# The bonus diagonal of an RWKV-style attention, moved from GpSimd and VectorE to TensorE

**Profiler page.** The page is one execution under the profiler, slowest core; times in us unless marked ns, Lnnn a source line. Parts: engine busy times, 40 slices in busy tenths (PEclk is TensorE's granted clock), DMA queues, the critical chain, the costliest instruction groups (busy, mean ns, idle before and its releaser), DMA issues.

```text
span 811.3 us, 25011 instructions
## 1 busy us (share of the span) xinstructions
PE 719.4 (89%) x10051; PEld 634.1 (78%) x10052; DVE 472.3 (58%) x841; ACT 299.9 (37%) x574; POOL 344.2 (42%) x362
## 2 busy tenths in 40 slices
PE   2888999999999997999989607999999999999993
PEld 2677887888878886888878506987899988899993
DVE  5967888887888887888874560364253446400000
ACT  4223343332423333343244303444444444444441
POOL 5620333315334154542152212555555556655552
PEclk9997999999999999999999957999999999999997
DMA  8430403314062140512000274243336343111100
GB/s 320 159 139 2 140 22 139 112 48 159 23 215 101 61 159 2 203 61 95 23 2 21 93 241 144 70 152 115 116 107 182 125 126 113 36 39 44 38 20 10
DMA packets 30903, 80.62 MB, mean 99 GB/s; under 512 B 3738, under 2 KB 14277, under 8 KB 29280
## 3 DMA queue, kind: packets, MB, share of 16 engines
q1 hardware_dynamic: 24608, 62.55, 22.8%
q0 software_dynamic: 5632, 15.99, 6.0%
q10 hardware_dynamic: 576, 0.79, 0.3%
HBM read 68.08 MB, written 12.62 MB: 99 GB/s over the span
## 4 chain that ended last, share of the span: by engine, by line
PE 64%; DVE 12%; issue 11%; DMA 5%; POOL 3%; ACT 3%; POOLq 1%; SPq 1%; DVEq 0%; ACTq 0%
PE PH L1275 13%; PE PL L1297 12%; PE PH L1100 10%; PE PL L1012 7%; PE PM L1133 6%; PE PL L1044 3%; PE PL L1283 2%; DMA RAW<-in_w 2%; DVE RKW L518 2%; DVE NMAX L574 2%; DVE T L525 2%; DVE HE L585 2%; PE PL L1028 2%; PE PL L1072 1%; PE PM L1059 1%
## 5 line engine op out<-in xcount | busy, mean ns | idle before, releaser
L1275 PE MATMUL PH<-WB,XT 128*128 x558 | 140.5, 405 | 3.2 <-POOL XT L430 3.2
L1297 PE MATMUL PL<-WB,LNT 128*128 x744 | 139.1, 343 | 4.2 <-POOL LNT L438 2.4
L1297 PEld LDWEIGHTS PL<-WB,LNT 128*128 128x128 f32 x744 | 129.9, 190 | 5.7 <-issue 5.7
L1100 PE MATMUL PH<-WB,XT 128*128 128x512 f32 x432 | 118.5, 420 | 15.9 <-DVE XT L567 15.8
L1275 PEld LDWEIGHTS PH<-WB,XT 128*128 128x128 f32 x558 | 104.2, 191 | 27.2 <-issue 3.8
L751 DVE CAST WB<-RAW 128x512 fp32r<-128x512 f32 x84 | 47.0, 573 | 132.0 <-PE PH L1275 78.0
L1133 PE MATMUL PM<-WB,LNT 128*128 128x394 f32 x576 | 112.2, 347 | 1.7 <-DVE LNT L597 1.7
L1100 PEld LDWEIGHTS PH<-WB,XT 128*128 128x128 f32 x432 | 81.3, 197 | 37.7 <-DVE XT L567 20.9
L438 POOL TENSOR_TENSOR LNT<-HE,LNT 128x512 fp32r<-128x512 f32 x62 | 82.6, 1351 | 60.0 <-ACT HE L974 59.9
L1133 PEld LDWEIGHTS PM<-WB,LNT 128*128 128x128 f32 x576 | 102.9, 188 | 3.8 <-issue 1.3
L1012 PEld LDWEIGHTS PL<-RKW 48*64 48x64 f32 x4608 | 78.9, 142 | 34.2 <-issue 19.9
(11 more groups left out here) (154 smaller groups left out, 983.5 us busy)
## 6 DMA issues: line engine op xcount, KB each, us to landing
RAW<-in_w SPq DMA_DIRECT2D x32, 768.0 KB, 4.7
RKW<-in_rkw SPq DMA_DIRECT2D x12, 1024.0 KB, 5.1
RAW<-in_rk_rows SPq DMA_DIRECT2D x12, 768.0 KB, 4.4
RKW<-xs POOLq DMA_DIRECT2D x33, 193.0 KB, 2.7
RKW<-in_rkw SPq DMA_DIRECT2D x12, 512.0 KB, 6.1
V<-in_v SPq DMA_DIRECT2D x12, 384.0 KB, 6.6
RKW<-in_w_in SPq DMA_DIRECT2D x1, 1536.0 KB, 9.7
RAW<-in_w_out SPq DMA_DIRECT2D x1, 1536.0 KB, 15.9
```

Of the source, the lines that this page charges most:

```text
L1100: last = nc.tensor.matmul(PH[:, 512 * half:512 * half + 512], XT[m % 2][x][:, k * P:(k + 1) * P], WIN[w][:, k, 512 * half:512 * half + 512 ...
L1275: last = nc.tensor.matmul(PH[:, 512 * half:512 * half + 512], XST[x][:, k * P:(k + 1) * P], WB[:, bass.ds(off + (w * WSZ + k * F + 512 * h ...
L1297: last = nc.tensor.matmul(PL[:, F + 512 * par:F + 512 * par + DM], HRT[x][:, k * P:(k + 1) * P], WB[:, bass.ds(off + ((2 + w) * WSZ + k * ...
```

**Old kernel.**

| | before |
|---|---|
| time, median of 3 runs | 821.32 us (815.92 to 822.81) |
| time of the profiled execution | 812.96 us |
| span of the profiled execution | 811.3 us |
| TensorE matmul busy | 719.4 us, 89% |
| VectorE busy | 472.3 us, 58% |
| GpSimd busy | 344.2 us, 42% |
| ScalarE busy | 299.9 us, 37% |
| chain that ended last: TensorE, VectorE, issue | 64%, 12%, 11% |
| HBM read | 68.08 MB |

**Task.**

```python
for t in range(S):                                   # S = 768, D = 48, 4 batches, 8 heads
    cur = np.einsum('bhd,bhe->bhde', u[None] * kt, vt)
    y[:, :, t] = np.einsum('bhd,bhde->bhe', rt, state + cur)
    state = wt[:, :, :, None] * state + np.einsum('bhd,bhe->bhde', kt, vt)
```

**Patch.** The second copy of r and k in token order (`rk_rows`) and the tile for the sums are gone. `u` comes as one column per pair of heads, in the layout in which r and k lie for the levels. r times u is formed in that layout (`scaled_r`: by VectorE for group 0, by GpSimd for the others). TensorE multiplies it with k, 64 x 64 per head and batch (`diagonal` of TensorE), into the same PSUM banks that the levels use (PH for group 0), and VectorE copies the diagonal into A under the identity mask (`diagonal` of VectorE). The diagonal of a group is now the first thing written into its A; the rest of A is zeroed once at the start.

```diff
-        RKR = RAW[:, WSZ:WSZ + 4 * DM].rearrange("p (r x) -> p r x", r=2)
-        U = RAW[:, WSZ + 4 * DM:WSZ + 5 * DM]
+        RU = RAW[:, WSZ:WSZ + W]
+        U = sb("U", [P, HP])
...
+        def diag_bank(g):
+
+            return PL[:, 0:W] if g else PH[:, :]
...
 # SyncE: load_rows(g), 0.77 MB a group, is gone from its stream
 # GpSimd, at the start of step g, for group g + 1:
-            def product(g):
...
-            def diagonal(g):
...
+            def scaled_r(g):
+
+                pool.wait_ge(rk_in[g % 2], 16 * (g // 2 + 1))
+                pool.wait_ge(s["diag_done"], g)
+                nc.gpsimd.tensor_tensor(RU.rearrange("p (q x) -> p q x", q=HP), RKW[g % 2][:, 0, :].rearrange("p (q x) -> p q x", q=HP),
+                                        U[:, :].unsqueeze(2).to_broadcast([P, HP, B * C]), ALU.mult).then_inc(s["ru_ready"], 1)
...
 # VectorE
-            def bonus(g):
...
+            def diagonal(g):
+
+                dve.wait_ge(s["diag_done"], g + 1)
...
+                    dve.wait_ge(s["y_done"], g - 1)
                 fence(dve)
-                nc.vector.copy_predicated(A[0][:, :, :], IDJ[:, :].bitcast(u32).unsqueeze(1).to_broadcast([P, 2 * H, C]),
-                                          A[1][:, :, :]).then_inc(s["diag_merged"], 1)
+                nc.vector.copy_predicated(A[g % 2][:, :, :],
+                                          IDJ[:, :].bitcast(u32).unsqueeze(1).to_broadcast([P, 2 * H, C]),
+                                          diag_bank(g).rearrange("p (x t) -> p x t", t=C)).then_inc(s["diag_copied"], 1)
...
                 if l == 0:
+                    dve.wait_ge(s["diag_copied"], g + 1)
...
+            scaled_r()
+            diagonal(0)
             for g in range(NG + 2):
...
-                if 1 <= g < NG - 1:
-                    bonus(g + 1)
...
                     decay(g, 5)
                     scores(g, 5)
                     pyramid(g, 5)
+                if g + 1 < NG:
+                    diagonal(g + 1)
                 if here:
                     solu(t1)
...
 # TensorE
             def levels(g, l):
...
+                if l == 0 and g:
+                    pe.wait_ge(s["diag_copied"], g + 1)
...
+            def diagonal(g):
+
+                if g == 0:
+                    pe.wait_ge(rk_in[0], 16)
+                else:
+                    pe.wait_ge(rk_in[g % 2], 16 * (g // 2 + 1))
+                    pe.wait_ge(s["lev_copied"], g * LV)
+                pe.wait_ge(s["ru_ready"], g + 1)
+                for pr in range(2):
+                    for q in range(HP):
+                        at = (pr * HP + q) * C
+                        for hh, j in ((0, 0), (1, 1), (0, 1), (1, 0)):
+                            b = q * B + 2 * pr + j
+                            last = nc.tensor.matmul(diag_bank(g)[cols(j), 512 * hh + at:512 * hh + at + C], lane(g, 1, hh, q, 2 * pr + j),
+                                                    RU[rows(hh), b * C:(b + 1) * C], start=True, stop=True)
+                last.then_inc(s["diag_done"], 1)
...
+            diagonal(0)
             for g in range(NG + 2):
...
                 if now:
                     levels(g, 5)
...
+                if g + 1 < NG:
+                    diagonal(g + 1)
                 if here:
                     down(t0, 0)
                     down(t0, 1)
```

More of the change, by code:

```diff
@@ L35, in view, with build @@
     return bass.AP(tensor=x.tensor, offset=x.offset + at, ap=[list(x.ap[0])] + [list(d) for d in dims])
-def build(nc, rkw, rk_rows, v, u_rows, w_in, g_ln, w_out, w_gate, w1, w2, out):
+def build(nc, rkw, v, u_cols, w_in, g_ln, w_out, w_gate, w1, w2, out):
     f32, f32r, bf16, i32, u32 = mybir.dt.float32, mybir.dt.float32r, mybir.dt.bfloat16, mybir.dt.int32, mybir.dt.uint32
@@ L56, in build @@
         T = [None] + [sb(f"T{l}", [G, W >> l]) for l in range(1, LV + 1)]
-        C0 = sb("C0", [P, 2 * H])
         A = [sb(f"A{p}", [P, 2 * H, C]) for p in range(2)]
@@ L127, in build @@
         RANK = PM[0][:, 0:2 * E].rearrange("p (i e) -> p i e", i=2)
-        names = ("rk0_in", "rk1_in", "w0_in", "w1_in", "v0_in", "v1_in", "rkr_in", "u_in", "wg_in", "gln_in", "win_in", "wout_in",
+        names = ("rk0_in", "rk1_in", "w0_in", "w1_in", "v0_in", "v1_in", "u_in", "wg_in", "gln_in", "win_in", "wout_in",
                  "consts", "ident_ready", "consts_f", "mask_step", "mask_made", "mask_ready", "win_high", "win_split", "gw_ready",
                  "mean_done", "wc_ready", "wct_done", "wct_copied", "wl_done", "wl_copied", "wout_high", "wl_high", "wout_split",
-                 "z_step", "z_ready", "c0_ready", "a0_zeroed", "diag_filled", "diag_merged",
+                 "ru_ready", "a_zeroed", "diag_done", "diag_copied",
                  "lev_done", "lev_copied", "decayed", "t_done", "state_read", "y_done", "y_copied", "kt_done", "kt_copied", "kv_done",
@@ L194, in _ @@
         def _(sp):
-            def load_rows(g):
-                sp.dma_start(RKR.rearrange("p r x -> p (r x)"), rk_rows[g, :, :]).then_inc(s["rkr_in"], 16)
             def load(g):
@@ L232, in weights @@
                     sp.dma_start(to2[:, j, :], w2[e, n * (F // 2):(n + 1) * (F // 2), :].rearrange("(j p) n -> p j n", p=P)).then_inc(s["raw_in"], 16)
+            sp.dma_start(U[:, :], u_cols).then_inc(s["u_in"], 16)
             load(0)
             sp.dma_start(WIN_RAW[:, :, :], w_in.rearrange("(k p) f -> p k f", p=P)).then_inc(s["win_in"], 16)
-            load_rows(0)
-            sp.dma_start(U, u_rows).then_inc(s["u_in"], 16)
             load_v(0)
@@ L242, in _ @@
             load_v(1)
-            sp.wait_ge(s["c0_ready"], 1)
-            load_rows(1)
             sp.wait_ge(s["win_split"], 4)
             load(1)
-            sp.wait_ge(s["c0_ready"], 2)
-            load_rows(2)
             for g in range(1, NG + 1):
@@ L254, in _ @@
                     load_v(g + 1)
-                if 3 <= g + 2 < NG:
-                    sp.wait_ge(s["c0_ready"], g + 2)
-                    load_rows(g + 2)
                 if g == 6:
@@ L266, in _ @@
             sp.wait_ge(s["w2_split"], 1)
-            sp.wait_ge(s["c0_ready"], NG)
+            sp.wait_ge(s["diag_done"], NG)
             sp.wait_ge(s["kv_done"], NG)
@@ L361, in _ @@
             nc.gpsimd.tensor_tensor(IDJ[:, :], IDENT[:, 0:C], IDENT[:, C:P], ALU.add).then_inc(s["ident_ready"], 1)
-            pool.wait_ge(s["u_in"], 16)
-            product(0)
             pool.wait_ge(s["ident_ready"], 2)
-            diagonal(0)
-            pool.wait_ge(s["diag_filled"], 1)
             nc.gpsimd.affine_select(out=LOWER, in_=LOWER, compare_op=ALU.is_gt, fill=0.0,
@@ L384, in _ @@
                 if g + 1 < NG:
-                    product(g + 1)
+                    scaled_r(g + 1)
                 if c >= 0:
@@ L388, in _ @@
                         pool.wait_ge(s["consts_f"], 1)
-                if g + 1 < NG:
-                    diagonal(g + 1)
                 if g == 8:
@@ L466, in _ @@
         def _(dve):
-            nc.vector.memset(A[0][:, :, :], 0.0).then_inc(s["a0_zeroed"], 1)
+            for p in range(2):
+                nc.vector.memset(A[p][:, :, :], 0.0).then_inc(s["a_zeroed"], 1)
             nc.vector.memset(WL[:, :, 0:2], 0.0)
@@ L476, in win_low, with scaled_r @@
                 nc.vector.tensor_tensor(lo, of, hi.bitcast(f32), ALU.subtract).then_inc(s["win_split"], 1)
-            def diagonal_merged():
-                dve.wait_ge(s["diag_filled"], 1)
-                dve.wait_ge(s["lev_copied"], LV - 1)
-                fence(dve)
-                nc.vector.copy_predicated(A[0][:, :, :], IDJ[:, :].bitcast(u32).unsqueeze(1).to_broadcast([P, 2 * H, C]),
-                                          A[1][:, :, :]).then_inc(s["diag_merged"], 1)
+            def diagonal(g):
+                dve.wait_ge(s["diag_done"], g + 1)
+                if g == 0:
+                    dve.wait_ge(s["ident_ready"], 2)
+                if g < 2:
+                    dve.wait_ge(s["a_zeroed"], g + 1)
+                else:
+                    dve.wait_ge(s["y_done"], g - 1)
+                fence(dve)
+                nc.vector.copy_predicated(A[g % 2][:, :, :],
+                                          IDJ[:, :].bitcast(u32).unsqueeze(1).to_broadcast([P, 2 * H, C]),
+                                          diag_bank(g).rearrange("p (x t) -> p x t", t=C)).then_inc(s["diag_copied"], 1)
+            def scaled_r():
+                dve.wait_ge(s["u_in"], 16)
+                dve.wait_ge(rk_in[0], 16)
+                nc.vector.tensor_tensor(RU.rearrange("p (q x) -> p q x", q=HP), RKW[0][:, 0, :].rearrange("p (q x) -> p q x", q=HP),
+                                        U[:, :].unsqueeze(2).to_broadcast([P, HP, B * C]), ALU.mult).then_inc(s["ru_ready"], 1)
             def centre():
@@ L531, in scores @@
                     dve.wait_ge(s["mask_ready"], 2 * l + 2)
[L532 to L537, removed]
+                if l == 0:
```

(11 more changed lines are left out.)

**After the run.** The kernel now needs 5.1% more time.

| | before | after |
|---|---|---|
| time, median of 4 runs | 820.15 us (815.92 to 822.81) | 863.16 us (855.96 to 864.73) |
| span of the profiled execution | 811.3 us | 863.0 us |
| TensorE matmul busy | 719.4 us, 89% | 752.1 us, 87% |
| VectorE busy | 472.3 us, 58% | 464.2 us, 54% |
| GpSimd busy | 344.2 us, 42% | 279.1 us, 32% |

The ratio is 1.0512, 95% interval 1.0436 to 1.0588: the kernel became 43 us slower. GpSimd lost 65 us of work, VectorE 8 us, and 9.6 MB less is read; TensorE has 33 us more.

What follows compares the result with a forecast made beforehand. TensorE was taken to bound the twelve-group stage. 821.3 us plus 40 for waits and new matmuls in ten groups, minus 13 given back, minus 1 in the first group, gave 847 us, range 826 to 862.

Steps and rivals of the forecast that it cites:

- forecast hole of 2.2 us: End of each group, ahead of the new matmuls: TensorE waits about 2.2 us for VectorE's last predicated copy, 2.3 with semaphores.
- Together 4.0 us per group, in ten steady groups 40 us: TensorE at each group's end: 2.3 us wait plus 1.7 us of new matmuls, 40 us over ten steady groups.
- the matmuls were put at 1.7 us: The 64 new matmuls of 64 columns at each group's end, estimated from 62 of 48 columns taking 1.24 us.
- What is given back: GpSimd's two products and the 0.95 us reduction go; VectorE reaches XT splits earlier, removing 13 of 15.8 us of waits.
- The first groups: First group: added multiply, matmuls and copy stand against less disturbed VectorE work, counted as minus 1 us.
- The wide copy on VectorE beside the down matmuls: The doubled VectorE copy runs beside the down matmuls at each group's end and should cost TensorE nothing.
- The opposite side: New matmuls and their wait fall into time TensorE loses anyway: about 805 us; faster by over 1% had chance 0.07.

**Why the prediction was wrong.**

The prediction forecast slower, 847 us with a range of 826 to 862. Measured were 863.16 us. The side was right, the size was not: 43 us were lost where 26 were forecast. The kernel became slower mainly because TensorE stands empty ahead of the new matmuls, 23.9 us in ten holes, and runs at half clock behind nine of them, 14.9 us more: 38.8 of the 49.8 us by which these ten ends of groups grew.

**The hole was seen, and the half clock behind it was missed.** The new matmuls write the PSUM banks of the level matmuls and so wait for VectorE's last masked copy. The forecast hole of 2.2 us is there, 2.22 us in nine groups and 3.88 us in group 1, 23.9 us in all. The step that failed is the sum "Together 4.0 us per group, in ten steady groups 40 us": it priced the hole and the matmuls, and took TensorE's speed behind the hole as unchanged. Measured were 49.8 us. The stretch from the last level matmuls to the next group's first went from 4.47 to 9.35 us in a typical group, by 4.9 us. Of that the matmuls are 1.1 us, the hole 2.3 and the half clock behind it 1.5 us, 14.9 us over ten groups. That the matmuls were put at 1.7 us was luck for the sum: it hid 6 of these 14.9 us. With filling matmuls in the hole and nothing else edited, the clock behind it stayed at full level in every group and these 14.9 us were gone. Put into a kernel with no bonus at all, with neither new matmuls nor copy, the wait alone cost 36 us. With the new matmuls moved between the two halves of the down matmuls, where their wait is over when TensorE comes to them, the kernel took 830.2 us, 1.017 of before instead of 1.0512. So most of the loss is a matter of where the matmuls stand, not of their work. The Trainium skill, page "TensorE: Matmul & The Clock Gate", section "HAM oscillation — how this bites in real kernels", describes a kernel that is set back to the lower clock by each of its waits between bursts; its waits are for DMAs and longer. The trace agrees with the setting back, after nine of ten holes, and differs in the length: here holes of 2.22 us were enough.

**What is given back was 8 us by the trace, not 13.** The forecast counted 13 us for GpSimd's two products and VectorE's reduction going. The mechanism held: the 60 decays took 1237 ns in the mean, here and in every other kernel without these products, and 1384 before; TensorE's waits for XT, the input tile of the dense layer that VectorE prepares, went from 15.8 to 5.2 us. The Trainium skill, page "SBUF — State Buffer", section "SBUF: two separate sides", says that a VectorE instruction with two inputs in SBUF and a GpSimd instruction that reads SBUF shut each other out; the trace agrees, with a decay of 1.94 us beside a product and 1.21 us alone. This is the product, in the kernel before; the decay started at 222.31 us:

```profile
221.35 1.81 POOL L307 TENSOR_TENSOR RAW<-RAW 128x768 f32<-128x768 f32 x1
```

But the parts of the groups outside the stretch at their end became only 8 us shorter in all. Over nine groups they were 7.9 us shorter with the new form and 14.5 us with no bonus at all, yet 13.5 us in the kernel with the filled hole, which has the new form too. So the new form need not give back less than was forecast. Most of the difference is seen: between 90 and 400 us TensorE stood 6.8 us in "issue" gaps inside two runs of small matmuls in the changed kernel, 2.5 us with the hole filled and 3.0 us without a bonus. What makes these gaps was not tried and stays open.

**The first groups were put at minus 1 us and cost plus 7.** VectorE's product of r and u and the new matmuls now stand ahead of everything: the first level matmuls start at 10.08 us, 6.53 before. The undisturbed VectorE wins most of that back in group 0 (the last level matmuls start at 31.84 us against 30.75). Then TensorE does group 1's new matmuls at 37.05 us and waits for VectorE to copy their diagonal, so that the first levels of group 1 come at 39.82 us against 36.23:

```profile
39.82 1.14 PE L986 MATMUL PL<-RKW 48*64 48x32 f32 x64 [1.60 <-DVE A L461]
```

By the end of group 1's levels it is 82.26 us against 75.16; the mean granted clock over these levels was 0.76 after and 0.87 before. With the new matmuls moved between the halves of the down matmuls, which changes nothing up to there, it was 79.90 us at 0.83, so that a part of the 7 us goes with the clock of the single run.

**The wide copy on VectorE beside the down matmuls cost TensorE nothing**, as forecast: with the hole filled it runs beside down matmuls that take 4.61 us, as long as before. The opposite side, that the hole would fall into time that TensorE loses anyway, had no support: 36 us for the wait alone.

By the traces the account closes: the last 24 down matmuls of the dense layer start 48.6 us later, 7.1 from the first groups (forecast minus 1), 49.8 from the ten ends of groups (holes 23.9, matmuls 11, clock 14.9; forecast 40), less 8.3 given back (forecast 13). The medians say 43 us: the profiled execution of the kernel before, 812.96 us, was quicker than any of its timed runs, and that of after was the slowest of its four.

The purpose of the change was reached where it did not count: the old bonus cost only 11 us (without any bonus the kernel takes 0.9866 of before), since most of it lay on engines with time to spare. The new one cost 53 us.

**What to carry to other kernels.**

When work is moved to the engine that is busiest, look first at what stands ahead of it in that engine's order: ten waits of 2 to 4 us and the half clock behind them cost 38.8 us, the 64 matmuls behind each wait 11 us in all. Put the work behind an item that is already released, so that this item covers the wait. And price a hole in TensorE's stream together with the speed of the matmuls behind it, not by its length alone.

**What was not expected of the hardware.**

A hole of 2.2 us, in a stream that was full before and after it, was enough for TensorE to fall to half clock, and not every time: after equal holes of 2.17 us in one run the 24 down matmuls took 6.09 us at one place and 4.58 us at another. Runs of that kernel differed too, 828 us at a mean granted clock of 0.953 and 840 us at 0.944 to 0.946; the second was not traced, so that its holes are not known to be the reason. Matmuls whose result nobody reads kept the clock up: the stretches behind the holes became 14.9 us shorter by the trace, the time ahead of them 6.7 us longer.
